# Hashed attention and two expert layers in one kernel: further tiles in two halves of the units, gate logits in column tiles, prologue reordered

**Profiler page.** How to read it: one execution, slowest core, us unless ns; L and a number is a source line. 1 busy time by engine, 2 the same in 40 slices (tenths; PEclk the granted TensorE clock), 3 DMA queues, 4 the chain that set the end, 5 groups by cost and what they waited for, 6 DMA issues and landing times.

```text
span 848.1 us, 13753 instructions
## 1 busy us (share of the span) xinstructions
PE 777.0 (92%) x5200; PEld 621.9 (73%) x5200; DVE 502.1 (59%) x868; ACT 412.6 (49%) x681; POOL 241.2 (28%) x234
## 2 busy tenths in 40 slices
PE   3899999999998699999999855999999999999996
PEld 1666566666664587888888725979798998889795
DVE  4888788787767875666666256616164553437121
ACT  4777777788787454455554141415052341425110
POOL 2000000000000324333443002646465463637241
PEclk9999999999999799999999886999999999999998
DMA  4524323040003567667665602726263564445110
GB/s 161 215 78 146 111 94 100 17 159 27 26 2 99 197 214 272 226 227 229 232 212 192 200 25 56 259 77 238 78 237 116 208 211 134 141 161 180 40 41 37
DMA packets 48536, 120.35 MB, mean 142 GB/s; under 512 B 9667, under 2 KB 11737, under 8 KB 48193
## 3 DMA queue, kind: packets, MB, share of 16 engines
q1 hardware_dynamic: 35568, 87.21, 30.9%
q0 software_dynamic: 10432, 25.48, 9.2%
q10 hardware_dynamic: 2448, 6.46, 2.0%
HBM read 104.09 MB, written 16.61 MB: 142 GB/s over the span
## 4 chain that ended last, share of the span: by engine, by line
PE 81%; DVE 8%; ACT 4%; DMA 3%; issue 2%; POOL 1%; SPq 0%; POOLq 0%; DVEq 0%; ACTq 0%
PE ps L1323 25%; PE ps L1304 25%; PE ps L1127 8%; PE ps L1152 7%; PE ps L1136 6%; PE ps L1292 2%; DVE row_low L750 2%; PE ps L1351 2%; PE ps L1367 2%; PE ps L1165 2%; DMA raw<-in_moe_w 1%; PE ps L1103 1%; ACT probs L489 1%; DMA xm<-x_tokens,ids 1%; DVE w_lo L974 1%
## 5 line engine op out<-in xcount | busy, mean ns | idle before, releaser
L974 DVE TENSOR_TENSOR w_lo<-raw,w_hi 128x1024 fp32r<-128x1024 f32 x120 | 145.4, 1225 | 40.8 <-ACT w_hi L609 40.5
L609 ACT ACTIVATE w_hi<-raw 128x1024 fp32r<-128x1024 f32 x120 | 125.0, 1055 | 88.9 <-PE ps L1304 58.6
L377 POOL DMA_INDIRECT xm<-x_tokens,ids x40 | 41.8, 1045 | 338.7 <-DVE ids L940 319.7
L1304 PE MATMUL ps<-w_hi,hT_hi 128*128 128x512 f32 (+1 forms) x320 | 128.5, 402 | 1.2 <-DVE hT_lo L985 1.2
L1304 PE MATMUL ps<-w_hi,hT_lo 128*128 128x512 f32 (+1 forms) x320 | 125.4, 392 | 0.0
L1304 PE MATMUL ps<-w_lo,hT_hi 128*128 128x512 f32 (+1 forms) x320 | 125.1, 391 | 0.0
L1127 PEld LDWEIGHTS ps<-K,Q 128*128 128x128 f32 (+1 forms) x384 | 67.0, 195 | 67.6 <-issue 40.6
L750 DVE TENSOR_REDUCE row_low<-ps 128x1 f32<-128x768 f32 x96 | 91.6, 955 | 41.7 <-PE ps L1127 40.8
L489 ACT ACTIVATE probs<-ps,exp_in 128x768 f32<-128x768 f32 x96 | 95.2, 991 | 24.9 <-DVE exp_in L754 23.6
L1127 PE MATMUL ps<-K,Q 128*128 128x512 f32 (+3 forms) x384 | 96.2, 374 | 6.6 <-DMA Q<-row_bits_Q 5.1
L1323 PE MATMUL ps<-xTm_hi,w_hi 128*128 128x224 f32 (+1 forms) x512 | 94.8, 307 | 3.6 <-issue 2.2
(11 more groups left out here) (218 smaller groups left out, 1013.9 us busy)
## 6 DMA issues: line engine op xcount, KB each, us to landing
raw<-in_moe_w SPq DMA_DIRECT2D x128, 512.0 KB, 4.7
rows_K<-in_k SPq DMA_DIRECT2D x8, 768.0 KB, 4.2
rows_Q<-in_q SPq DMA_DIRECT2D x8, 768.0 KB, 5.7
v<-in_v SPq DMA_DIRECT2D x8, 384.0 KB, 3.3
out<-zero_row ACTq DMA_DIRECT2D x1, 3072.0 KB, 14.3
x_tokens<-x_sb ACTq DMA_DIRECT2D x2, 1536.0 KB, 5.9
x_sb<-x_tokens SPq DMA_DIRECT2D x12, 256.0 KB, 5.2
xm<-x_tokens,ids POOLq DMA_INDIRECT x40, 3.5
```

What stands on the lines that cost most here:

```text
L377: return g.indirect_dma_start(out=dst, out_offset=None, in_=rows, in_offset=bass.IndirectOffsetOnAxis(ap=idx, axis=0), bounds_check=rows.s ...
L609: a.activation(w_hi[E % 2][:, c, :], raw[:, c % RING, :], ACT.Copy).then_inc(split_hi, 1)
L974: v_.tensor_tensor(w_lo[E % 2][:, c, :], raw[:, c % RING, :], w_hi[E % 2][:, c, :].bitcast(f32), ALU.subtract).then_inc(split_lo, 1)
L1304: last = te.matmul(ps[0:rows, bank, :], x_[:, fc, h * P:h * P + rows], w_[par][:, c, w], start=(fc == 0 and i == 0), stop=(fc == KF - 1 an ...
```

**Old kernel.**

| | before |
|---|---|
| median of 3 runs | 850.99 us (848.88 to 851.63) |
| profiled execution, its span | 849.84 us, 848.1 us |
| TensorE (PE) busy | 777.0 us, 92% |
| VectorE (DVE), ScalarE (ACT) busy | 502.1 us, 412.6 us |
| GpSimd (POOL) busy | 241.2 us |
| chain that ended last | PE 81%, DVE 8%, ACT 4%, DMA 3% |
| 44 turns of `ident`, ahead of the second routing | 5.02 us |

**Computes.**

```python
q_bits = (einsum('bhsd,dk->bhsk', q, proj) > 0)          # six bits; k the same
scores = where(q_bucket == k_bucket, scale * q @ k.T, -1e9)
x = softmax(scores) @ v                                   # 2 batches, 8 heads, 768 x 64
# layer 1: x is 1536 x 512, expert of a token: argmax of its cosine with expert_emb / tau
out[mask] = gate_w * (relu(x[mask] @ w1[e]) @ w2[e])      # w1 512 x 1024, w2 1024 x 512
# layer 2, on the output of layer 1
noisy = x @ w_gate + log1p(exp(x @ w_noise)) * noise
out[mask] += top2_w * (relu(x[mask] @ w1[e]) @ w2[e])     # the two best experts of a token
```

**Modification.**

- A further tile works in two halves of the hidden units. Half 0's relu and turn overlap with half 1's product with w1, and half 1's with half 0's product with w2.
- The rows of a further tile are turned ahead: `x_rest` stands in every macro tile, four steps before its end, and again inside `rest`, between the two halves of the product with w2, for the tile after this one. So rows are turned behind every expert, whether or not there is a further tile. GpSimd's list of work is left in its order.
- The gate logits of layer 2 are plain fp32 products, one 128-row block of the contraction per column group, summed when they are turned back (a matrix `fold` in place of `ident`). The split of x and of the gate weights into high and low parts goes; ScalarE and VectorE each copy every second turned tile.
- Prologue: GpSimd's constants in another order, the loads of `proj` and `tau` spread over two queues, the bit rows of the first pair over three; the norm of `expert_emb` is taken before the attention; 30 turns of `ident` stand ahead of the bit products and 34 ahead of the first scores.

```diff
 # GpSimd
                 def rest_x(k, r):
-                    wait(s["xr_ps"], r + 1)
+                    wait(s["xr_ps"], k + 1)
                     g.tensor_copy(idx_x[:], rest_id[:, 0, bass.ds(r, 1)]).then_inc(s["idx_x"], 1)
...
 # TensorE
+            keep_clock(WARM[0])
             pe.wait_ge(proj_done, 4)
...
+            keep_clock(WARM[1])
             for s in range(2):
                 operands_ready(0, s)
                 score(0, s)
...
                     for kk in range(KD):
-                        te.matmul(ps[0:4 * NX, LOGIT_T[gr % 2], :], gate_hl[:, kk].rearrange("p a e -> p (a e)"),
-                                  x2T_hi[gr % 2][:, kk, :], start=(kk == 0), stop=False)
-                    for kk in range(KD):
-                        last = te.matmul(ps[0:2 * NX, LOGIT_T[gr % 2], :], gate_hl[:, kk, 0, :],
-                                         x2T_lo[gr % 2][:, kk, :], start=False, stop=(kk == KD - 1))
+                        last = te.matmul(ps[kk * RT:(kk + 1) * RT, LOGIT_T[gr % 2], :], gate_w[:, kk, :],
+                                         x2T[gr % 2][:, kk, :], start=True, stop=True)
...
-                        last = te.transpose(ps[:, LOGIT, t * 4 * NX:(t + 1) * 4 * NX], logT[:, t * P:(t + 1) * P],
-                                            ident[0:4 * NX, 0:4 * NX])
+                        last = te.matmul(ps[:, LOGIT, t * 2 * NX:(t + 1) * 2 * NX], logT[:, t * P:(t + 1) * P],
+                                         fold[:], start=True, stop=True)
...
-                    keep_clock(44)
-                    pe.wait_ge(gate_split, 2)
+                    keep_clock(66)
...
                             if (h, fc) in X_AT[0:MT] and e + 1 < NX:
                                 x_macro(e + 1, X_AT.index((h, fc)))
+                            if (h, fc) == (MT - 1, KF - 4):
+                                x_rest(r0 + e)
                         last.then_inc(s["ym_ps"], 1)
 
+                def x_rest(k):
+                    pe.wait_ge(s["xr_in"], 16 * (k + 1))
+                    pe.wait_ge(s["xr_ev"], k + 1)
+                    te.transpose(ps[:, XTR, 0:P], xr[:], ident[:]).then_inc(s["xr_ps"], 1)
+
                 def rest(e, r):
...
+                    def up(c, kks):
+                        for kk in kks:
+                            for w_ in (w_hi, w_lo):
+                                for j in range(QR):
+                                    f = (halves * j + c) * P
+                                    last = te.matmul(ps[j * RT:(j + 1) * RT, H_BANKS[c], 0:P], xTr[:, kk, :],
+                                                     w_[par][:, kk, f:f + P].bitcast(f32),
+                                                     start=(kk == 0 and w_ is w_hi), stop=(kk == KD - 1 and w_ is w_lo))
...
+                    pe.wait_ge(s["xr_ev"], r + e + 2)
+                    up(0, (0, 1, 2, 3))
+                    up(1, (0, 1))
+                    turn(0)
+                    up(1, (2, 3))
                     pe.wait_ge(s["yr_ev"], r + 1)
...
+                    down_rest(0, (0, 1))
+                    turn(1)
+                    down_rest(0, (2, 3))
+                    x_rest(r + e + 1)
+                    down_rest(1, (0, 1, 2, 3)).then_inc(s["yr_ps"], 1)
```

More of the change, by code:

```diff
@@ L100, in attention_moe_kernel @@
         tau_sb = sb("tau_sb", [P, 1])
-        gate_w = sb("gate_w", [P, KD, 2 * NX])
-        gate_hl = sb("gate_hl", [P, KD, 2, 2 * NX], f32r)
-        r_sum = sb("r_sum", [P, NT, 2 * NX])
+        gate_w = sb("gate_w", [P, KD, RT])
+        fold = sb("fold", [P, 2 * NX])
         noise_sb = sb("noise_sb", [P, NT, NX])
@@ L118, in attention_moe_kernel @@
         table = sb("table", [1, 2])
+        xTr = sb("xTr", [P, KD, RT])
         r_exp = sb("r_exp", [P, NT, NX])
@@ L161, in attention_moe_kernel @@
         place[0] = arena_x
-        hTr, xTr = sb("hTr", [P, KF // QR, P]), sb("xTr", [P, KD, RT])
-        hid = sb("hid", [P, F // QR])
+        hTr = sb("hTr", [P, KF // QR, P])
+        hid = sb("hid", [P, KF // QR, P])
         place[0] = arena + 2 * NCH * CW * 4
-        x2T_hi = [sb(f"x2T_hi{i}", [P, KD, LG * P], f32r) for i in range(2)]
-        x2T_lo = [sb("x2T_lo0", [P, KD, LG * P], f32r)]
+        x2T = [sb(f"x2T{i}", [P, KD, LG * P]) for i in range(2)]
+        logT = sb("logT", [P, 4 * LG * P])
         r_log, r_tmp, r_shift, r_slot, r_u, r_w, r_lnw = (
@@ L172, in attention_moe_kernel @@
         r_ohb = sb("r_ohb", [P, NT, NX], bf16)
-        x2T_lo.append(sb("x2T_lo1", [P, KD, LG * P], f32r))
-        logT = sb("logT", [4 * NX, NT * P])
         oh_lo = sb("oh_lo", [P, 2, NT, P], fp16)
@@ L187, in attention_moe_kernel @@
         pool_pass, filled = sem("pool_pass"), sem("filled")
-        k_zero, k_ready = sem("k_zero"), sem("k_ready")
+        k_first, k_zero, k_ready = sem("k_first"), sem("k_zero"), sem("k_ready")
         dve_step, pool_step, act_step = sem("dve_step"), sem("pool_step"), sem("act_step")
@@ L195, in attention_moe_kernel @@
         bits_ps, mask_done, bits_in, ot_ps = sem("bits_ps"), sem("mask_done"), sem("bits_in"), sem("ot_ps")
+        bits_sw = sem("bits_sw")
         score_ps, min_done, max_done, exp_done = sem("score_ps"), sem("min_done"), sem("max_done"), sem("exp_done")
@@ L199, in attention_moe_kernel @@
         inv_a, inv_b = sem("inv_a"), sem("inv_b")
-        rx_hi, lg_ps, lg_ev, gate_split, sums_ready = (
-            sem(n) for n in ("rx_hi", "lg_ps", "lg_ev", "gate_split", "sums_ready"))
+        lg_ps, lg_ev, fold_ready = (sem(n) for n in ("lg_ps", "lg_ev", "fold_ready"))
         x_out = sem("x_out")
-        rx_ps, rx_ev, rx_sq, logit_ps = sem("rx_ps"), sem("rx_ev"), sem("rx_sq"), sem("logit_ps")
+        rx_ps, rx_act, rx_dve, rx_sq, logit_ps = sem("rx_ps"), sem("rx_act"), sem("rx_dve"), sem("rx_sq"), sem("logit_ps")
         rt_act, rt_pe = sem("rt_act"), sem("rt_pe")
@@ L223, in attention_moe_kernel @@
         UP_BANKS, XTR, XTM, YR, YM = 3, 3, 4, 5, 6
-        H0, HT = 0, 2
+        H_BANKS, HT_BANKS = (0, 1), (2, 0)
         LOGIT, COUNT, IDB = 6, 7, 5
@@ L229, in attention_moe_kernel @@
         STEPS = 2 * QC
+        WARM = (30, 34)
         PV_AT = {1: (0, 1), 2: (2,), 3: (3,), 4: (4,), 5: (5,)}
@@ L234, in flat, with place_bits @@
             return t[:].rearrange("p h s -> p (h s)")
-        def place_bits(eng, n, j, thirds=range(3)):
+        def place_bits(eng, n, j, thirds=range(3), landed=bits_in):
             name = "KQ"[j]
@@ L240, in place_bits @@
                 eng.dma_start(flat(opd[name + "2"][n % 2])[D:D + UP, t * GW:(t + 1) * GW].bitcast(f32),
-                              row_bits[name][32 * t:32 * t + UP, :]).then_inc(bits_in, 16)
+                              row_bits[name][32 * t:32 * t + UP, :]).then_inc(landed, 16)
         def chunk_src(w1, w2, e, c):
@@ L254, in raw_count @@
             return 16 * ((NCH // RING) * E + c // RING + 1)
-        r_logits = ps[:, LOGIT, 0:NT * 4 * NX].rearrange("p (t a e) -> p t e a", a=2, e=2 * NX)
+        r_logits = ps[:, LOGIT, 0:NT * 2 * NX].rearrange("p (t e) -> p t e", e=2 * NX)
         X_AT = ((0, 2), (0, 6), (1, 3))
@@ L281, in load_v @@
                              v_src[b, :, 2 * hp:2 * hp + 2, :]).then_inc(v_in[n % 2], 16)
-            for half in range(2):
-                sp.dma_start(proj_raw[half * D:(half + 1) * D, :], proj).then_inc(c_proj, 16)
+            sp.dma_start(proj_raw[0:D, :], proj).then_inc(c_proj, 16)
             load_rows(0)
-            place_bits(sp, 0, 0)
+            place_bits(sp, 0, 0, (0, 2))
             place_bits(sp, 0, 1, (2,))
@@ L291, in _ @@
             load_v(1)
-            sp.dma_start(tau_sb[:], tau.rearrange("(o a) -> o a", o=1).partition_broadcast(P)).then_inc(c_tau, 16)
+            sp.wait_ge(k_zero, 1)
             for i, w in enumerate((w_gate, w_noise)):
@@ L338, in _ @@
             g = nc.gpsimd
-            g.memset(ident[:], 0.0)
+            g.memset(proj_two[:], 0.0)
+            g.memset(zeros[:], 0.0)
+            g.memset(row_low[:, :, 0:1], -1.0)
+            g.iota(lane_i[:], [[0, 1]], base=0, channel_multiplier=1).then_inc(k_first, 1)
+            g.memset(gate_w[:], 0.0)
+            g.memset(ident[:], 0.0).then_inc(k_zero, 1)
+            pool.wait_ge(k_zero, 1)
+            g.affine_select(out=ident[:], in_=ident[:], compare_op=ALU.not_equal, fill=1.0, base=0,
+                            pattern=[[-1, P]], channel_multiplier=1).then_inc(k_ready, 1)
+            for rows in (*xm[0:2], xr, *ym[0:2], yr, zero_row):
+                g.memset(rows[:], 0.0)
+            g.memset(part_ssq[:], 0.0)
+            place_bits(pool, 0, 0, (1,), bits_sw)
+            place_bits(pool, 0, 1, (1,), bits_sw)
             g.memset(before_bf[:], 1.0)
             g.memset(ones_bf[:], 1.0)
-            for rows in (*xm[0:2], xr, *ym[0:2], yr, zero_row):
-                g.memset(rows[:], 0.0)
             g.memset(gate_m[:], 0.0)
             g.memset(gate_r[:], 0.0)
```

(166 more changed lines are left out.)

**Outcome.** New time over old: 1.0217, so slower.

The changed kernel takes 869.12 us (median of 4 runs, 865.82 to 870.0) beside 849.93 us of the kernel before on the same chip: ratio 1.0217, 95% interval 1.0182 to 1.0252. The prediction forecast the right direction, 855 us, but its range ended at 863 us.

What follows compares the result with a forecast made beforehand. TensorE was taken to bound the kernel, except in the prologue and second routing, where loads and small operations do. From 851 us, +12.5 (further tiles), +2 (turns), -7.5 (routing) and -3 (prologue) gave 855 us, range 842 to 863.

Steps and rivals of the forecast that it cites:

- Further tiles: Layer 2's four further tiles: TensorE waits inside each for rows gathered late, each ending 3.1 us later; +12.5 us in all.
- Turns behind all sixteen experts: Rows turned behind every expert, with or without a further tile: about sixteen turns of 0.11 to 0.15 us, +2 us.
- Layer 1: Layer 1's macro tiles: no term of their own in the sum, only their part of the +2 us for added turns.
- Second routing: Gate logits of layer 2: after the last load some 3.5 us, first exponential near 493 instead of 500.58 us; -7.5 us.
- Prologue: Start of the kernel: first scores about 1.2 us earlier, a warm clock and the norm out of the way; -3 us.
- The sum: Whole kernel: 851 + 12.5 + 2 - 7.5 - 3 = 855 us; slower was given 0.58.

**Why the prediction had the direction right and the size wrong.**

The kernel became 2.2% slower (849.93 to 869.12 us; ratio 1.0182 to 1.0252) for two reasons. The larger: in each of four further tiles of layer 2 TensorE waits for rows that are gathered inside that same tile, 13.5 us in sum, and then runs at half clock; layer 2 grew by 16.7 us. With the turn of those rows taken out alone the kernel took 849.29 us, about 20 us less, of which 12.9 showed in layer 2 of the profiled execution. The second: the code for a further tile became longer by some 128 instructions of TensorE, and in layer 1, where no expert has such a tile and the code is jumped over every time, TensorE starts the next expert late; layer 1 grew by 10.6 us. With that code and its jump left out of layer 1 alone the kernel took 862.2 us, about 7 us less. The two are not quite separate: taking out the turn, which also shortens the skipped code, made layer 1 5.0 us shorter. Without both it took 842.42 us, 0.8% less than the kernel before the change (ratio 0.9888 to 0.9944).

- **Further tiles, forecast +12.5 us, measured +16.1.** The mechanism was right: the turn for the next tile waits for a gather that GpSimd issues late, behind two others and the last write of the macro tile. The four experts with such a tile went from 43.9 to 47.5 to 48.2 us. The wait was smaller than thought, 3.5 us in the first tile instead of 5.1 (13.5 us over four): the tile's work up to the turn took 6.2 us instead of 5.4, and the rows landed 2.45 us after issue instead of 3.2. The term left out was the clock: behind the wait the granted clock of the last 64 products was 0.58, and they took 3.3 us where 1.85 had been put. The four experts' differences sum to 16.1 us. With the turn taken out, such an expert took 42.7 us where no other stall hit it, so the halves and the turn made ahead in the macro tile save 1.2 us a tile; the prediction had 1.37 us for the halves and 0.6 for the turn.
- **Turns behind all sixteen experts, forecast +2 us: about right.** One takes 0.11 us in the stream; the four experts of layer 2 without a further tile became 0.1 us longer on average. Sixteen such turns come to 1.8 us.
- **Layer 1, forecast no change beside those turns, measured +10.6 us: the failed step.** The sum priced what is executed and took code that isn't executed as free. In layer 1 no expert has a further tile, yet the gaps ahead of the macro tiles 2 to 8 grew from 0.7 to 6.8 us in all, the longest 3.07 us. Behind the two longest, of 1.92 and 3.07 us, the granted clock was 0.54 over 3 us and 0.50 over 6 us, and the 96 products with w1 took 12.58 and 13.85 us instead of 10.95. 128 instructions added to that code for each expert in the kernel before, and never executed there, made layer 1 grow from 183.3 to 193.8 us and the kernel from 851.19 to 861.93. The instruction queue moved 64 packets instead of 60, and 53 instead of 69 when the changed kernel lost that code: code that is jumped over is brought in all the same. The Trainium skill ("Runtime: NRT & Kernel Launch", section "Instruction fetch mechanics") says that code comes in blocks of 16 KB and that a taken branch out of the blocks at hand stalls until its target is fetched. The trace agrees on the block, 0.98 MB in 60 packets, and on the stall behind a jump.
- **Second routing, forecast -7.5 us, measured -3.0.** The prediction put one turn, one product and one turn back behind the last load and took TensorE as otherwise free. In the trace TensorE was busy for 11.44 us of the 12.18 from 491.78 to 503.96 us. The first group of gate logits took 1.94 us at a granted clock of 0.50, after a stretch in which TensorE had waited for loads (busy 4.20 of 5.90 us); the third took 1.06 at 1.00. Each turn back through `fold` took about 1 us where the old one took 0.43 (the last row is of the kernel before):

```profile
493.46 1.94 PE L1233 MATMUL ps<-x2T,gate_w 128*32 128x512 f32 x8
...
501.12 1.06 PE L1233 MATMUL ps<-x2T,gate_w 128*32 128x512 f32 x8
...
502.90 1.06 PE L1241 MATMUL ps<-fold,logT 128*128 128x16 f32 x8 [0.71 <-ACT logT L668]
...
499.52 0.43 PE L1237 MATMUL ps<-ident,logT 32*128 32x32 f32 x4 [0.32 <-ACT logT L654]
```

- **Prologue, forecast -3 us, measured -4.4** at the start of layer 1. The first scores start at 14.33 us instead of 15.44, and the first block of scores takes 1.68 us instead of 2.93. These two come to 2.4 us; where the other 2 us come from was not looked into.
- **The sum.** -4.4 in the prologue, +10.6 in layer 1, -3.0 in the routing and +16.7 in layer 2 give +19.9 us, against the forecast of +4. The direction was right for the reason given, the wait inside the further tiles: with layer 1's skipped code left out, the kernel was still slower than before, 862.2 against 851.19 us. Of the 15.9 us by which the sum fell short, 9.6 are layer 1, 4.5 the routing and 3.2 layer 2 (with half of the +2 us for turns put to each layer); the prologue took 1.4 back.

What stays open: why some jumps cost 0.2 us and one 3 us. The shorter code of the kernel before was jumped over as often and cost 0.7 us in layer 1. In layer 2, with only the turn taken out, two experts with a further tile lost over 4 us each to gaps of 2.45 and 3.03 us, and the slower products behind them (granted clock 0.55), without a named cause, shortly after a jump. Where the code lies against the 16 KB blocks may decide it; that wasn't tried. Nor is it known why the lower clock followed a gap of 1.92 us in one run and not one of 2.30 us in another.

**What to carry to other kernels.**

A turn or load made ahead must have its data requested ahead as well: before a wait is moved earlier on one engine, look in the trace at when the engine that issues the data gets to it. Code that is mostly jumped over is not free on an engine that is the bottleneck: with the longer code a single jump cost up to 3.9 us here, so keep it short or leave it out where it can't be needed. And a wait of some 3 us on TensorE should be priced with the slower products behind it: here 1.1 to 1.5 us in each further tile, and 2.9 us behind the longest gap of layer 1.

**What was not expected of the hardware.**

- Lengthening code that is only jumped over cost 10.7 us in eight jumps: 1,024 instructions that never ran (128 in each) brought four more packets of 16 KB and gaps up to 3.85 us ahead of the next product.
- The profile put the longest of these gaps down to what another engine did last (here a split of the next expert's weights) and others to "issue"; the packet count of the instruction queue (64 for 60) is the row that gives it away.
- After a gap of 3.85 us the granted clock was 0.51 over the next 5.8 us, so that one gap cost about 6.7 us in all (3.85, and half of the 5.8).
